# Two feed-forward weight matrices kept in full precision in SBUF and split into 16-bit halves in the last stage instead of the first

## The edit

`w_in` and `w_out` are loaded in float32 into two tiles that stay for the whole kernel (`t.wi_raw`, `t.wo_raw`), in eight blocks with a semaphore each; `w_out` goes in blocks of rows instead of blocks of columns. Attention only takes the largest absolute value of each half block, into its own column of `t.io_max`. The feed-forward stage makes one scale for each whole matrix from these columns ahead of its first group, and splits the matrices into `wi16` and `wo16` block by block in its first group, two blocks (`w_in`) and one block (`w_out`) ahead of their use. The factors `unit` and `o_row` become one constant and one column.

```diff
--- before.py
+++ after.py
...
-
-    def w_parts(b, k):
-
-        i, u = b // 2, b % 2
-        if u == 0:
-            raw = w_raw.rearrange("p (c f) -> p c f", c=KC)[:, k, :]
-            return [raw] + [t.wi16[:, h, k, i * WI:(i + 1) * WI] for h in range(2)]
-        r = slice(k * FC2 // 4, (k + 1) * FC2 // 4)
-        raw = w_raw.rearrange("p (c f) -> p c f", c=FC2)[:, r, :]
-        return [raw] + [t.wo16[:, h, r, i * WO:(i + 1) * WO] for h in range(2)]
...
         def load_block(b):
-            i, u = b // 2, b % 2
-            wait(sp, wlow_done, 4 * b)
-            if u == 0:
-                sp.dma_start(w_raw.rearrange("p (c f) -> p c f", c=KC),
-                             t.w_in.rearrange("(c p) f -> p c f", p=P)[:, :, i * WI:(i + 1) * WI]).then_inc(wio_in, 16)
+            if b < BLK:
+                at = slice(b * WI, (b + 1) * WI)
+                sp.dma_start(t.wi_raw[:, :, at], t.w_in.rearrange("(c p) f -> p c f", p=P)[:, :, at]).then_inc(wio_in[b], 16)
             else:
-                sp.dma_start(w_raw.rearrange("p (c n) -> p c n", c=FC2),
-                             t.w_out.rearrange("(c p) n -> p c n", p=P)[:, :, i * WO:(i + 1) * WO]).then_inc(wio_in, 16)
+                r = slice((b - BLK) * FC2 // BLK, (b - BLK + 1) * FC2 // BLK)
+                sp.dma_start(t.wo_raw[:, r, :], t.w_out.rearrange("(c p) n -> p c n", p=P)[:, r, :]).then_inc(wio_in[b], 16)
...
         def queries_T(n):
             pe.wait_ge(qrow_ready, n + 1)
             wait(pe, qT_ready, n)
-            if n % 4 == 1 and 4 < n < 36:
-                pe.wait_ge(wtop_done, n // 4)
...
-        def spread_max(b):
-
-            pe.wait_ge(wmax_done, b + 1)
-            pe.wait_ge(qT_ready, 4 * b + 5)
-            m.matmul(ps_q[:, 0:P], wmax[:].broadcast_to([P, P]), t.ident[:], start=True, stop=True).then_inc(wtop_ps, 1)
         def spread_expert_max():
...
                 places(PAIRS - 1)
-            if n % 4 == 3 and n < 32:
-                spread_max(n // 4)
             if 1 <= n <= NTL:
...
-        def high(b, k):
-            act.wait_ge(wscale_done, b + 1)
-            raw, high, _ = w_parts(b, k)
-            a.activation(high, raw, ACT.Copy, scale=wscale[:, 0:1]).then_inc(whigh_done, 1)
...
                 exponentials(n)
             if n + 2 < NTL:
                 gather_q(n + 2)
-            if n % 4 == 0 and 4 <= n <= 32:
-                high(n // 4 - 1, 2)
-                high(n // 4 - 1, 3)
             if n >= 1:
                 copy_pT(n - 1)
             if n < NTL and j == 2 and r >= 1:
                 gate_exponentials(r - 1)
-            if n % 4 == 3 and n < 32:
-                high(n // 4, 0)
-                high(n // 4, 1)
             if n == NTL - 1:
@@ -989,31 +943,13 @@
             v.tensor_tensor(base[:], base[:], ps_m[:, E * n:E * n + E], ALU.add).then_inc(based, 1)
         def block_half_max(b, h):
-            if h == 0:
-                dve.wait_ge(wio_in, 16 * (b + 1))
-            v.tensor_reduce(half_max[:, h:h + 1], w_raw[:, h * KC * WI // 2:(h + 1) * KC * WI // 2], AX.X, ALU.max,
-                            apply_absolute_value=True).then_inc(half_done, 1)
-            if h == 1:
-                dve.wait_ge(half_done, 2 * (b + 1))
-                wait(dve, wtop_ps, b)
-                v.tensor_reduce(wmax[:], half_max[:], AX.X, ALU.max).then_inc(wmax_done, 1)
-
-        def block_top(b):
-            dve.wait_ge(wtop_ps, b + 1)
-            wait(dve, whigh_done, 4 * b)
-            v.tensor_reduce(wtop[:], ps_q[:, 0:P], AX.X, ALU.max).then_inc(wtop_done, 1)
-
-        def block_split(b):
-            dve.wait_ge(wtop_done, b + 1)
-            scale_from_max(link, v, wtop[:], wbits[:], wscale[:], winv[:])
-            link(v.tensor_copy(t.s_io[:, b % 2, b // 2:b // 2 + 1], wscale[:]))
-            link(v.tensor_copy(t.inv_io[:, b % 2, b // 2:b // 2 + 1], winv[:]))
-            dve.sem_inc(wscale_done, 1)
-
-        def block_low(b, k):
-            raw, high, low = w_parts(b, k)
-            dve.wait_ge(whigh_done, 4 * b + k + 1)
-            v.scalar_tensor_tensor(low, raw, wscale[:, 0:1], high, ALU.mult, ALU.subtract).then_inc(wlow_done, 1)
+            dve.wait_ge(wio_in[b], 16)
+            if b < BLK:
+                part = t.wi_raw[:, KC // 2 * h:KC // 2 * (h + 1), b * WI:(b + 1) * WI]
+            else:
+                r0 = (b - BLK) * FC2 // BLK + h * FC2 // BLK // 2
+                part = t.wo_raw[:, r0:r0 + FC2 // BLK // 2, :]
+            v.tensor_reduce(t.io_max[:, 2 * b + h:2 * b + h + 1], part, AX.XY, ALU.max, apply_absolute_value=True)
         def expert_max(k, c):
             if c == 0:
...
-            if live and step == 2:
-                block_low(b, 0)
-                block_low(b, 1)
             if 29 <= n < 33:
                 expert_max(0, n - 29)
             if 32 <= n < 36:
                 expert_max(1, n - 32)
             if n >= 2:
                 rows_out(n - 2)
-            if live and step == 1:
-                block_top(b)
             if n < NTL and j == 4:
                 gates_in_place(r, 2)
             if r + 1 < PAIRS and j in (7, 8):
@@ -1115,13 +1046,8 @@
                     v.tensor_reduce(t.wmax[:, k:k + 1], w_part[:, k, :], AX.X, ALU.max).then_inc(t.wmax_done, 1)
             if live and step == 0:
                 block_half_max(b, 1)
-            if live and step == 1:
-                block_split(b)
-            if live and step == 2:
-                block_low(b, 2)
-                block_low(b, 3)
             if n == NTL:
-                dve.wait_ge(wtop_ps, 2 * PAIRS + 1)
+                dve.wait_ge(wtop_ps, 1)
                 v.tensor_reduce(t.wtop[:], ps_q[:, 0:2 * P].rearrange("p (k s) -> p k s", k=2), AX.X, ALU.max).then_inc(t.wtop_done, 1)
                 weight_scales(t, dve, v, 0)
         choose(PAIRS)
...
         m = nc.tensor
+
+        def spread_weights():
+
+            pe.wait_ge(io_done, 1)
+            for k in range(2):
+                mm = m.matmul(ps_o[:, 0, k * P:(k + 1) * P], io_top[:, k:k + 1].broadcast_to([P, P]), t.ident[:],
+                              start=True, stop=True)
+            mm.then_inc(io_ps, 1)
         def spread(g):
...
+            if first:
+                pe.wait_ge(wi_low_done, f + 1)
             par = g % 2
             for c in range(KC):
                 if f == 0 and first:
                     pe.wait_ge(yT_ready, c + 1)
                 for wh, yh in ((0, 0), (0, 1), (1, 0)):
-                    mm = m.matmul(ps_h[:, f % 2, :], t.wi16[:, wh, c, f * P:(f + 1) * P],
+                    mm = m.matmul(ps_h[:, f % 2, :], wi16[:, wh, c, f * P:(f + 1) * P],
                                   yT[:, par, (2 * c + yh) * GROUP:(2 * c + yh + 1) * GROUP] if isinstance(g, int) else
                                   yT[:, bass.ds(par, 1), (2 * c + yh) * GROUP:(2 * c + yh + 1) * GROUP].rearrange("p o s -> p (o s)"),
                                   start=(c == 0 and wh + yh == 0), stop=(c == KC - 1 and wh == 1))
...
         def output(g, f):
             pe.wait_ge(low_done, FC2 * g + f + 1)
+            if isinstance(g, int) and g == 0:
+                pe.wait_ge(wo_low_done, f + 1)
+                if f == 0:
+                    pe.wait_ge(io_ready, 1)
             for j in range(GT):
                 if f == 0:
                     wait(pe, o_ready, GT * (g - 1) + j + 1)
                 for ah, wh in ((0, 0), (0, 1), (1, 0)):
-                    mm = m.matmul(ps_o[:, j, :], act16[ah][f % 2][:, j * P:(j + 1) * P], t.wo16[:, wh, f, :],
...
-                         scale=h_scale[:, bass.ds((g % 2) * BLK + b, 1)]).then_inc(sig_done, 1)
+                         scale=h_scale[:, bass.ds(g % 2, 1)]).then_inc(sig_done, 1)
+
+        def wi_high(f):
+            a.activation(wi16[:, 0, :, columns(f)], t.wi_raw[:, :, columns(f)], ACT.Copy,
+                         scale=io_scale[:, 0:1]).then_inc(wi_high_done, 1)
+
+        def wo_high(f):
+            a.activation(wo16[:, 0, f, :], t.wo_raw[:, f, :], ACT.Copy, scale=io_scale[:, 1:2]).then_inc(wo_high_done, 1)
         def high_half(g, f):
             act.wait_ge(act_done, FC2 * g + f + 1)
@@ -1651,6 +1611,11 @@
             for f in range(FC2):
                 sigmoid(g, f)
                 high_half(g, f)
+                if isinstance(g, int) and g == 0:
+                    if f + 2 < FC2:
+                        wi_high(f + 2)
+                    if f + 1 < FC2:
+                        wo_high(f + 1)
                 if f == 4 and not last:
                     high(g + 1)
                 if f in (7, 9, 11, 13) and not last:
@@ -1658,6 +1623,10 @@
         a.activation(warm[:], t.ident[:, 0:1], ACT.Sigmoid).then_inc(warmed, 1)
+        act.wait_ge(io_ready, 1)
+        wi_high(0)
+        wi_high(1)
+        wo_high(0)
         act.wait_ge(yscale_done, 1)
         for k in range(KC):
```

(77 more changed lines are left out.)

## The computation

```python
# attention: batch 8, 8 heads, 576 rows, head size 64; keys and values averaged over 8 rows
k_p = k.reshape(B, H, Sp, pool, D).mean(axis=3)
v_p = v.reshape(B, H, Sp, pool, D).mean(axis=3)
scores = scale * np.matmul(q, k_p.transpose(0, 1, 3, 2))
attn = softmax(scores)            # max subtracted, 1e-09 added to the sum
x = np.matmul(attn, v_p)          # -> 4608 rows of 512
# experts: the best of 8 by x @ w_gate
out[mask] = gate_w[mask, None] * eom[mask, e, None] * (np.maximum(x[mask] @ w1[e], 0.0) @ w2[e])
# feed-forward network
h = x @ w_in
g = h * (1.0 / (1.0 + np.exp(-h)))
return (g @ w_out).astype(np.float32)
```

## Baseline

| | before |
|---|---|
| time, median of 3 runs | 1594.98 us (1593.61 to 1596.26) |
| the profiled execution | 1596.96 us, span 1595.2 us |
| TensorE (PE) busy | 1462.8 us, 92% |
| VectorE (DVE) busy | 815.0 us, 51% |
| ScalarE (ACT) busy | 583.2 us, 37% |
| GpSimd (POOL) busy | 229.0 us, 14% |

### One profiled run, no edit

One profiled execution on the slowest core, in us unless ns is written; L12 is line 12 of the kernel. 1 busy time (PEld: TensorE's weight loads), 2 busy tenths in 40 slices (PEclk: granted clock), 3 DMA queues, 4 the chain that ended last, 5 costly groups with the idle time before them and its releaser, 6 DMA issues. The chain is left out here.

```text
span 1595.2 us, 26865 instructions
## 1 busy us (share of the span) xinstructions
PE 1462.8 (92%) x8305; PEld 786.8 (49%) x8306; DVE 815.0 (51%) x1427; ACT 583.2 (37%) x867; POOL 229.0 (14%) x328
## 2 busy tenths in 40 slices
PE   5887975599989899999959999999999999999998
PEld 4776764344444454555424444444444444444443
DVE  4888897776777766333333342525243434343323
ACT  2554543255444445343323232323232232323222
POOL 5755722011111122111100000000000000000000
PEclk9988887899999999999979999999999999999999
DMA  9585742444233331111110010101000000000000
GB/s 293 117 252 171 236 149 107 146 149 150 86 144 137 135 116 40 53 40 47 47 66 27 1 54 0 53 0 39 14 26 26 26 26 26 26 26 0 25 2 27
DMA packets 55561, 123.90 MB, mean 78 GB/s; under 512 B 4432, under 2 KB 20816, under 8 KB 53200
## 3 DMA queue, kind: packets, MB, share of 16 engines
q1 hardware_dynamic: 45904, 91.55, 17.4%
q0 software_dynamic: 9600, 31.63, 5.7%
HBM read 91.35 MB, written 31.81 MB: 77 GB/s over the span
## 5 line engine op out<-in xcount | busy, mean ns | idle before, releaser
L1585 PE MATMUL ps_o<-wo,act 128*128 128x512 f16 x1728 | 396.5, 379 | 0.9 <-DVE act L1718 0.9
L1572 PE MATMUL ps_hf<-yT,wi 128*128 (+1 forms) x1728 | 396.7, 379 | 0.0
L1713 DVE SCALAR_TENSOR_TENSOR act_f<-ps_hf,unit,sig 128x512 f32<-128x512 f32 x144 | 108.1, 750 | 376.7 <-ACT sig L1636 376.1
L1585 PEld LDWEIGHTS ps_o<-wo,act 128*128 128x128 f16 x1728 | 168.9, 98 | 205.3 <-DVE act L1718 1.9
L1572 PEld LDWEIGHTS ps_hf<-yT,wi 128*128 128x128 f16 x1728 | 167.9, 98 | 194.6 <-issue 0.3
L1294 PE MATMUL ps_he<-w,xT_e 128*128 x960 | 225.8, 394 | 25.8 <-ACT xT_e L1369 15.4
L1636 ACT ACTIVATE sig<-ps_hf,h_scale 128x512 f32<-128x512 f32 x144 | 99.0, 688 | 384.5 <-PE ps_hf L1572 384.5
L1323 PE MATMUL ps_ye<-w,hT_e 128*128 x960 | 213.7, 379 | 1.3 <-ACT hT_e L1341 1.3
L1294 PEld LDWEIGHTS ps_he<-w,xT_e 128*128 128x128 f16 x960 | 95.7, 101 | 150.7 <-issue 49.4
L1718 DVE TENSOR_TENSOR act<-act_f,act 128x512 f16<-128x512 f32 x144 | 99.7, 692 | 106.8 <-ACT act L1647 106.8
L1323 PEld LDWEIGHTS ps_ye<-w,hT_e 128*128 128x128 f16 x960 | 92.2, 98 | 105.6 <-issue 1.8
(11 more groups left out here) (218 smaller groups left out, 1293.8 us busy)
## 6 DMA issues: line engine op xcount, KB each, us to landing
raw<-in_moe_w SPq DMA_DIRECT2D x16, 2048.0 KB, 8.3
x_sb<-x_sorted POOLq DMA_DIRECT2D x44, 258.0 KB, 3.0
raw<-in_k SPq DMA_DIRECT2D x12, 768.0 KB, 9.5
raw<-in_v SPq DMA_DIRECT2D x12, 768.0 KB, 11.7
y_in<-y_rows SPq DMA_DIRECT2D x9, 1024.0 KB, 4.8
out<-o_sb SPq DMA_DIRECT2D x9, 1024.0 KB, 3.8
w<-in_q SPq DMA_DIRECT2D x8, 640.0 KB, 8.8
w<-in_q SPq DMA_DIRECT2D x8, 512.0 KB, 9.8
```

Source lines behind the costliest of these rows:

```text
L1572: mm = m.matmul(ps_h[:, f % 2, :], t.wi16[:, wh, c, f * P:(f + 1) * P], yT[:, par, (2 * c + yh) * GROUP:(2 * c + yh + 1) * GROUP] if isins ...
L1585: mm = m.matmul(ps_o[:, j, :], act16[ah][f % 2][:, j * P:(j + 1) * P], t.wo16[:, wh, f, :], start=(f == 0 and ah + wh == 0), stop=(f == FC ...
L1713: v.scalar_tensor_tensor(act_f[f % 2][:], ps_h[:, f % 2, :], unit[:, b:b + 1], sig[f % 2][:], ALU.mult, ALU.mult).then_inc(act_done, 1)
```

## Measured

Run time went down by 1.8%.

The changed kernel takes 1565.94 us (median of 4 runs, 1563.91 to 1568.18) against 1594.3 us beside it: a ratio of 0.9822, 95% interval 0.9804 to 0.9839, 28.4 us less. The profiled execution has a span of 1564.8 us.

The account below looks back on a forecast made before the run. The prediction took TensorE's idle time in attention, 40 us and some beyond 200 us, as limiting the gain. From 1595 us it took 20 off for attention and added 1 for the feed-forward group: 1576 us, range 1558 to 1590.

Parts of the forecast that it names:

- The gain would come from attention alone: In attention: removing the splitting of the weights gives back about 20 us, the only gain in the sum.
- the first feed-forward group would take the halves in its gaps: First feed-forward group: 1.8 us of VectorE and 1.4 us of ScalarE per block mostly fit 3.27 and 3.28 us gaps; charge 1 us.
- The way to a slower kernel: First feed-forward group: TensorE waits for all 52 us of splitting while attention gives 20 us back: 1627 us; slower had chance 0.04.
- VectorE's time was the resource: In attention: VectorE, nearly full like TensorE, loses 27.8 us of low halves, not expected back in full.
- ScalarE stood 17.0 us for the scales: In attention: ScalarE waited 17.0 us before its 21.4 us of high halves, the next tile's copies behind it; no separate gain.
- About 20 us were recoverable: In attention: TensorE idles 26 and 14 us in two stretches; of these and some beyond 200 us, about 20 us recoverable.
- the 16 products that spread the maxima: In attention: the TensorE matmuls that spread the maxima go, along with eight chains of short scale steps; no time given.
- The loads wait for no split any more: In attention: loads of the weights no longer wait for splitting; no time given.

## Looking back

### Why the prediction was right, and where its sum was short

The main cause: the splitting of the two matrices left attention, where VectorE was busy for 68 and 82% of two stretches and TensorE for 74 and 86%, for the feed-forward network, where TensorE is busy for 98% of the time and the splitting runs beside it. With the scales, high and low halves all put back in attention, and only the loads left as changed, 22.0 us of the gain were gone; with only the loads put back as they were, 5.4 us. Each is good to 4 to 5 us, and together they make up the gain within that (27.7 us, as the mean of two measurements).

- *The gain would come from attention alone, and the first feed-forward group would take the halves in its gaps, for about 1 us.* Right. Attention became 30.6 us shorter, the experts 0.4 longer, the feed-forward network 0.2 shorter. VectorE's gap between blocks went from 3.27 to 1.49 us and ScalarE's from 3.28 to 1.60. The way to a slower kernel, TensorE waiting for all 52 us of splitting, did not begin: from its first product of the network to the same later one TensorE took 85.9 us in both kernels.
- *VectorE's time was the resource.* Right in kind. With the low halves alone put back, waiting for nobody, 9.9 us came back for 31.7 us of instructions: a third. Scales and high halves put back without low halves gave 16.3 us in one measurement and 9.9 in another, so on top of them the low halves gave 22.0 - 16.3 = 5.7 or 22.0 - 9.9 = 12.1 us. VectorE, 64 and 77% busy in the two stretches of the changed kernel, had room for part of what was added.
- *ScalarE stood 17.0 us for the scales, with the copies for the next tile behind it.* The wait was real, its price small. With that wait removed from a kernel that had scales and high halves back, 15.2 us of standing vanished and the time fell by 2.2 us, within the uncertainty. The waits in a list do not add up to a price: what counts is how far something behind them was needed sooner.
- *About 20 us were recoverable of TensorE's 40 us of idle time (100 - 73.74 and 100 - 85.99).* This is the term that was too small: attention became 30.6 us shorter. That the total of 1566 us still lay in the range is owed to the range's width (down to 1558), not to the sum. The step took TensorE's busy time as a floor. In attention the idle time fell from 291.41 - 212.69 = 78.7 to 260.80 - 198.31 = 62.5 us, 16.2 less, near what was forecast; the busy time fell by another 14.4. 3.7 us of that are the 16 products that spread the maxima, which the prediction named and did not price. The rest are the same matmuls with shorter records, at a mean granted clock of 0.90 instead of 0.88:

The output products, 0 to 291.41 us before:

```profile
L705 PE MATMUL ps_x<-w 128*128 128x162 f32 (+4 forms) x480 | 90.0, 354 | 13.0 <-DVE xrow L933 10.7 <-ACT w L821 1.2 <-DVE w L933 0.6
```

and 0 to 260.8 us in the changed kernel:

```profile
L678 PE MATMUL ps_x<-w 128*128 128x162 f32 (+4 forms) x480 | 85.6, 341 | 8.0 <-DVE xrow L887 7.3 <-DVE w L899 0.5
```

480 matmuls of the same shapes take 341 instead of 354 ns each. Most of this is the granted clock: 71.8 us of attention passed at the lower of its two levels (1.2 GHz) before, 51.2 us after. Of these 480 records 93 fell into such stretches before and 62 after; they took 490 and 493 ns each, the others 322 and 318 ns. The shift from 93 to 62 alone makes about 11 of the 13 ns (an estimate from these means). No run tried what the clock was worth by itself. The Trainium skill ("Perfetto Trace Analysis", Identifying the Most-Contended Engine) warns that the matmul busy share is not a good measure of how close TensorE is to its limit. The trace agrees to this extent: 14.4 us of "busy" were no floor.

- *The loads wait for no split any more.* Named, and charged nothing. The load queue had stood 93.1 us for low halves; with the loads alone held back and cut as they were, 5.4 us returned, about as much as the uncertainty. With the splitting in attention the loads may have cost more: with all of it put back and the loads left free, the kernel stayed 3 to 8 us faster than before. Whether by the holding back, the order of the blocks or the 512-byte rows of `w_out` was not tried apart.

Open: the share of the scale chain against the rest. With the scales alone put back 6.2 us returned by the ratio, 11 us in the profiled execution, which was the slowest of its six.

### What to carry to other kernels

Work that is needed late can be done in the stage where the engines that do it idle beside the limiting one; compare the gap per step of that stage (here 3.3 us) with the work per step (1.8 and 1.4 us by the rows in attention). Here a move of some 47 us of work cost nothing that could be measured. When work leaves a stage with two busy engines, the other engine's idle time need not bound the gain: here its busy time fell too, in good part because fewer of its products ran at the lower clock. Put parts back one at a time and all together, because a wait of 15 us may be worth 2 or nothing, and one run with a matching number can point to the wrong mechanism.

### What the runs showed of the hardware

The same low half, 128 x 512 from float32 to 16 bits, took 0.94 (`w_in`) and 0.89 us (`w_out`) on average in attention and 0.75 us in the feed-forward network, where GpSimd does nothing. The averages hide two kinds: in the kernel before, 26 of the 32 in attention took 0.74 to 0.75 us and six took 1.09 to 2.31 us, and all six ran while GpSimd had a TENSOR_TENSOR of its own at work; the 24 with none beside them took 0.74 to 0.75 us. The worst pair in attention, before the change, ran beside GpSimd's additions (timeline):

```profile
56.26 3.22 POOL L544 TENSOR_TENSOR raw<-raw 128x768 f32<-128x768 f32 x2
56.31 3.72 DVE L1016 SCALAR_TENSOR_TENSOR wi<-w,wscale,wi 128x512 f16<-128x512 f32 x2
```

1.86 us each on average, two and a half times 0.75, and the next tile's maximum starts only after it, at 59.96 us; in the changed kernel that tile's maximum starts at 50.42 us, 9.5 us sooner, where the tile before had been 4.6 us sooner (45.33 against 49.94 us). The Trainium skill ("SBUF — State Buffer", Who interferes with whom) says that a VectorE instruction with two SBUF inputs contends with a GpSimd instruction that reads SBUF; the low half has two such inputs. The trace agrees, as the six long instructions all stand beside such instructions of GpSimd, but no run here took GpSimd's work away to show it.
